# A local attention span of 232 keys in place of 256, ahead of two feed-forward layers

**Profiler page.** How to read it: one execution, slowest core, us unless ns; L and a number is a source line. 1 busy time by engine, 2 the same in 40 slices (tenths; PEclk the granted TensorE clock), 3 DMA queues, 4 the chain that set the end, 5 groups by cost and what they waited for, 6 DMA issues and landing times.

```text
span 471.0 us, 7456 instructions
## 1 busy us (share of the span) xinstructions
PE 462.9 (98%) x2734; PEld 379.4 (81%) x2734; DVE 397.5 (84%) x728; ACT 287.3 (61%) x500; POOL 92.1 (20%) x159
## 2 busy tenths in 40 slices
PE   7899999999999999999999999999999999999997
PEld 5677778778888888888888888888888888888887
DVE  6999988999999979898989899999588889675770
ACT  6999997756666566455555655554445645654451
POOL 5989950000000000000000000000193043010100
PEclk9999999999999999999999999999999999999999
DMA  8999865000000000000023433330500000011011
GB/s 304 351 353 329 313 235 182 1 0 1 0 1 0 0 1 1 1 0 0 2 89 94 152 92 91 111 106 29 180 0 24 22 24 24 0 46 45 1 45 47
DMA packets 13719, 38.79 MB, mean 82 GB/s; under 512 B 1776, under 2 KB 4464, under 8 KB 12528
## 3 DMA queue, kind: packets, MB, share of 16 engines
q1 hardware_dynamic: 11808, 32.45, 19.2%
q0 software_dynamic: 1296, 5.24, 3.8%
q10 hardware_dynamic: 576, 0.60, 0.4%
HBM read 35.13 MB, written 3.15 MB: 81 GB/s over the span
## 4 chain that ended last, share of the span: by engine, by line
PE 90%; DVE 6%; ACT 2%; DMA 1%; issue 0%; SPq 0%; DVEq 0%
PE ps L1572 8%; PE ps L1571 8%; PE ps L1570 8%; PE ps L1500 8%; PE ps L1502 8%; PE ps L1501 8%; PE ps L1635 4%; PE ps L1637 4%; PE ps L1463 4%; PE ps L1636 4%; PE ps L1426 4%; PE ps L1444 3%; PE ps L1645 3%; PE ps L1643 3%; PE ps L1644 3%; PE ps L1617 2%
## 5 line engine op out<-in xcount | busy, mean ns | idle before, releaser
L1500 PE MATMUL ps<-tok_hi,bank_a_hi 128*128 128x512 f32 x192 | 75.3, 392 | 0.8 <-DVE poly L1117 0.6
L1570 PE MATMUL ps<-gate_hi,bank_b_hi 128*128 128x512 f32 x192 | 74.8, 389 | 0.2 <-issue 0.2
L1502 PE MATMUL ps<-tok_hi,bank_a_lo 128*128 128x512 f32 x192 | 74.8, 389 | 0.0
L1501 PE MATMUL ps<-tok_lo,bank_a_hi 128*128 128x512 f32 x192 | 74.7, 389 | 0.0
L1571 PE MATMUL ps<-gate_lo,bank_b_hi 128*128 128x512 f32 x192 | 74.7, 389 | 0.0
L1572 PE MATMUL ps<-gate_hi,bank_b_lo 128*128 128x512 f32 x192 | 74.7, 389 | 0.0
L657 ACT ACTIVATE quad<-ps 128x1024 f32<-128x1024 f32 x23 | 23.7, 1029 | 51.2 <-DVE rest L1131 51.2
L582 ACT ACTIVATE probs<-negs,small 128x256 f32<-128x256 f32 (+1 forms) x96 | 45.9, 483 | 0.7 <-DVE small L953 0.4
L487 POOL TENSOR_SCALAR probs<-probs,small 128x256 f32<-128x256 f32 (+1 forms) x96 | 43.8, 472 | 9.4 <-DVE small L964 9.4
L1500 PEld LDWEIGHTS ps<-tok_hi,bank_a_hi 128*128 128x128 f32 x192 | 36.0, 188 | 9.3 <-DVE poly L1117 1.4
L660 ACT ACTIVATE absh<-ps,small 128x1024 f32<-128x1024 f32 x23 | 25.6, 1114 | 29.1 <-PE ps L1572 29.1
(11 more groups left out here) (175 smaller groups left out, 1013.3 us busy)
## 6 DMA issues: line engine op xcount, KB each, us to landing
v_sb<-in_v_win SPq DMA_DIRECT2D x8, 704.0 KB, 6.1
bank_a_raw<-in_w_in SPq DMA_DIRECT2D x4, 1024.0 KB, 8.3
bank_b_raw<-in_w_out SPq DMA_DIRECT2D x4, 1024.0 KB, 8.2
out_dram<-out_sb SPq DMA_DIRECT2D x11, 256.0 KB, 2.0
q_sb<-in_q_t SPq DMA_DIRECT2D x14, 192.0 KB, 4.6
k_sb<-in_k_win SPq DMA_DIRECT2D x7, 384.0 KB, 7.0
k_sb<-in_k_win SPq DMA_DIRECT2D x7, 320.0 KB, 5.1
bank_a_raw<-in_w_in SPq DMA_DIRECT2D x8, 256.0 KB, 2.7
```

The lines of the kernel that those rows point to most:

```text
L1500: pe.matmul(banks(bank, 1), bank_a_hi[:, f, ws], x_hi, start=(k == 0), stop=False)
L1501: pe.matmul(banks(bank, 1), bank_a_hi[:, f, ws], x_lo, start=False, stop=False)
L1502: mm = pe.matmul(banks(bank, 1), bank_a_lo[:, f, ws], x_hi, start=False, stop=(k == KT - 1))
L1570: pe.matmul(banks(4 + k, 1), bank_b_hi[:, f, ws], g_hi, start=first, stop=False)
```

**Starting point.**

| what | us |
|---|---|
| median of 3 runs (lowest, highest) | 473.94 (472.77, 474.53) |
| the profiled execution's own time | 472.8 |
| its span in the profile | 471.0 |
| PE busy over the span | 462.9 |
| stretch 25 to 40 (15.00 us), inside the attention: PE / DVE / ACT / POOL busy | 14.99 / 14.76 / 14.89 / 13.88 |
| same stretch: share of time in which the DMA engines are busy | 0.92 |
| stretch 12 to 25: share of time in which the DMA engines are busy | 0.99 |
| first two steps' scores start (PE) | 4.69 |
| scores of the third step start, after a wait for keys whose load was issued at 2.12 | 6.45 |

**Reference program.**

```python
batch, n_heads, seq, head_dim = (2, 8, 768, 64)
n_global, n_local = (8, 96)

scores = scale * np.matmul(q, k.transpose(0, 1, 3, 2))
rel = pos[:, None] - pos[None, :]
is_global = pos[None, :] < int(n_global)
is_local = (rel >= 0) & (rel < int(n_local))
keep = is_global | is_local
dist = np.where(is_global & ~is_local, float(n_local), np.abs(rel).astype(np.float32))
scores = scores + (-slopes[:, None, None] * dist[None, :, :])[None]
scores = np.where(keep, scores, -1000000000.0)
a = np.exp(scores - np.max(scores, axis=-1, keepdims=True))
a = a / (np.sum(a, axis=-1, keepdims=True) + 1e-09)
attn = np.matmul(a, v)                       # (2, 8, 768, 64), then laid out as (1536, 512)
...
h = x @ w_in                                 # 512 -> 2048, rational gate, then @ w_out back to 512
...
h = x @ w_in2                                # 512 -> 1024, softmax gate, normalisation, then @ w_out2
```

**Modification.** The span becomes 232 keys: 8 global, 96 of the left block, 128 own. The scores, bias, exponential and normalisation work on 232 columns. The probabilities are kept in tiles of 256 columns whose first 24 are zeros, set once, so that the transposes, the copies out of PSUM and the product with the values keep their shapes. The left values stay on their own partitions; the rows below are zeros (24 partitions, set once) and the global values (8 partitions). The layout in HBM is as before, so that a load of keys is cut into runs of 224 and of 8 columns, and a load of values into three DMAs. The general path can now serve fewer counts (a local window of up to 97 in place of 121 takes the fast path).

```diff
-WIN = 2 * P
-MAX_LOCAL = P - GLOBALS + 1
-KW = P + (BLOCKS - 1) * WIN
+BACK = 96
+PREV = GLOBALS + BACK
+WIN = PREV + P
+MAX_LOCAL = BACK + 1
+PACK = 2 * P
+GAP = PACK - WIN
+KW = P + (BLOCKS - 1) * PACK
+KEY_COLS = P + (BLOCKS - 1) * WIN
...
-    probs = [at(f"probs{i}", [P, 2, WIN], F32, w + i * SLICE) for i in range(PB)]
+    probs = at("probs", [P, PB, 2, PACK], F32, w)
...
+    def key_parts(b, pair_no, half):
+        blocks = KEY_BLOCKS[half]
+        dst = k_sb[b][:, P:KEY_COLS].rearrange("p (n c) -> p n c", c=WIN)[:, blocks]
+        src = k_win[b, pair_no][:, P:KW].rearrange("p (n c) -> p n c", c=PACK)[:, blocks]
+        return (dst[:, :, GLOBALS:WIN], src[:, :, PACK - WIN + GLOBALS:PACK]), (dst[:, :, 0:GLOBALS], src[:, :, 0:GLOBALS])
...
         def load_qk(b, pair_no, halves=(0, 1)):
             for half in halves:
-                for dst, src, part in ((q_sb, q_t, Q_COLS[half]), (k_sb, k_win, K_COLS[half])):
-                    sp.dma_start(dst[b][:, part], src[b, pair_no][:, part]).then_inc(qk_loaded[b][half], 16)
+                loaded = qk_loaded[b][half]
+                sp.dma_start(q_sb[b][:, Q_COLS[half]], q_t[b, pair_no][:, Q_COLS[half]]).then_inc(loaded, 16)
+                if half == 0:
+                    sp.dma_start(k_sb[b][:, 0:P], k_win[b, pair_no][:, 0:P]).then_inc(loaded, 16)
+                left_own, globals_ = key_parts(b, pair_no, half)
+                sp.dma_start(*left_own).then_inc(loaded, 16)
+                sp.dma_start(*globals_).then_inc(loaded, 16)
         def load_first_qk():
-            for part, loaded in ((slice(0, 2), first_loaded), (slice(2, 3), qk_loaded[0][0])):
-                q_part = slice(part.start * P, part.stop * P)
-                k_part = slice(max(WIN * part.start - P, 0), WIN * part.stop - P)
-                sp.dma_start(q_sb[0][:, q_part], q_t[0, 0][:, q_part]).then_inc(loaded, 16)
-                sp.dma_start(k_sb[0][:, k_part], k_win[0, 0][:, k_part]).then_inc(loaded, 16)
+            sp.dma_start(q_sb[0][:, Q_COLS[0]], q_t[0, 0][:, Q_COLS[0]]).then_inc(first_loaded, 16)
+            sp.dma_start(k_sb[0][:, 0:P], k_win[0, 0][:, 0:P]).then_inc(first_loaded, 16)
+            left_own, globals_ = key_parts(0, 0, 0)
+            sp.dma_start(*left_own).then_inc(qk_loaded[0][0], 16)
+            sp.dma_start(*globals_).then_inc(qk_loaded[0][0], 16)
         def load_v(b, pair_no):
-            sp.dma_start(v_sb[b][:], v_win[b, pair_no]).then_inc(v_loaded[b], 16)
+            src, left, kept = v_win[b, pair_no], slice(BLOCKS, 2 * BLOCKS - 1), slice(P - BACK, P)
+            sp.dma_start(v_sb[b][:, 0:BLOCKS], src[:, 0:BLOCKS]).then_inc(v_loaded[b], 16)
+            sp.dma_start(v_sb[b][kept, left], src[kept, left]).then_inc(v_loaded[b], 16)
+            sp.dma_start(v_sb[b][GAP:P - BACK, left], src[0:GLOBALS, left]).then_inc(v_loaded[b], 16)
...
-            act.activation(probs[pbuf][:, h, lo:WIN], negs[n % NB_NEGS][h][:, lo:WIN], ACT.Exp, scale=-1.0,
+            act.activation(probs[:, pbuf, h, GAP + lo:PACK], negs[n % NB_NEGS][h][:, lo:WIN], ACT.Exp, scale=-1.0,
...
+        dve.memset(probs[:].rearrange("p n h c -> p (n h) c")[:, :, 0:GAP], 0.0).then_inc(zeros_ready, 1)
+        for b in range(B):
+            dve.memset(v_sb[b][0:GAP, BLOCKS:2 * BLOCKS - 1], 0.0).then_inc(zeros_ready, 1)
...
-        of_globals = dist[:].rearrange("p (n c) -> p n c", c=P)[:, 0:3:2, 0:GLOBALS]
-        dve.scalar_tensor_tensor(of_globals, keyno[:], nl_col, of_globals, ALU.max, ALU.min).then_inc(dve_step, 1)
+        for i in range(2):
+            of_globals = dist[:, i * WIN:i * WIN + GLOBALS]
+            dve.scalar_tensor_tensor(of_globals, keyno[:], nl_col, of_globals, ALU.max, ALU.min).then_inc(dve_step, 1)
...
             if n == 0:
                 pe.wait_ge(first_loaded, 32)
-            if i % 3 == 0 and n or n == 2:
-                pe.wait_ge(qk_loaded[b][i // 3], 32 * pr + 32)
+            if n == 1 or i == 0 and n:
+                pe.wait_ge(qk_loaded[b][0], first_half_loaded(b, pr))
+            if i == 3:
+                pe.wait_ge(qk_loaded[b][1], QK_STEP[1] * (pr + 1))
...
-                kc = slice(WIN * i - P, WIN * i + P) if i else slice(0, P)
-                dst = scores_of(n, h)[:, 0 if i else P:WIN]
+                kc = slice(P + (i - 1) * WIN, P + i * WIN) if i else slice(0, P)
+                dst = scores_of(n, h)[:, 0 if i else PREV:WIN]
```

More of the change, by code:

```diff
@@ L84, in attention_feed_forwards @@
     tok_raw = at("tok_raw", [P, KT, T], F32, TOK_LO)
-    slot_bytes = 4 * (S + KW + (2 * BLOCKS - 1) * P)
+    slot_bytes = 4 * (S + KEY_COLS + (2 * BLOCKS - 1) * P)
     q_sb = [at(f"q_sb{b}", [P, S], F32, B_HI + b * slot_bytes) for b in range(B)]
-    k_sb = [at(f"k_sb{b}", [P, KW], F32, B_HI + b * slot_bytes + 4 * S) for b in range(B)]
-    v_sb = [at(f"v_sb{b}", [P, 2 * BLOCKS - 1, P], F32, B_HI + b * slot_bytes + 4 * (S + KW)) for b in range(B)]
+    k_sb = [at(f"k_sb{b}", [P, KEY_COLS], F32, B_HI + b * slot_bytes + 4 * S) for b in range(B)]
+    v_sb = [at(f"v_sb{b}", [P, 2 * BLOCKS - 1, P], F32, B_HI + b * slot_bytes + 4 * (S + KEY_COLS)) for b in range(B)]
     w = WORK
@@ L99, in attention_feed_forwards @@
     w += 4 * KB
-    probs = [at(f"probs{i}", [P, 2, WIN], F32, w + i * SLICE) for i in range(PB)]
+    probs = at("probs", [P, PB, 2, PACK], F32, w)
     w += PB * SLICE
-    probs_t = [at(f"probs_t{i}", [P, 2, 2 * WIN], F32, B_LO + 16 * KB + i * 2 * SLICE) for i in range(TB)]
+    probs_t = [at(f"probs_t{i}", [P, 2, 2 * PACK], F32, B_LO + 16 * KB + i * 2 * SLICE) for i in range(TB)]
     w = WORK + 22 * KB
@@ L113, in attention_feed_forwards @@
     warm = at("warm", [P, P], F32, B_LO + 16 * KB)
-    keyno = at("keyno", [P, 2, GLOBALS], F32, B_LO)
+    keyno = at("keyno", [P, GLOBALS], F32, B_LO)
     small = at("small", [P, 160], F32, WORK + 28 * KB + 512)
@@ L208, in turned_at @@
     def turned_at(n, r, first):
-        return banks(4 + r, 1)[:, n % 2 * WIN + first * D:n % 2 * WIN + (first + 1) * D]
+        return banks(4 + r, 1)[:, n % 2 * PACK + first * D:n % 2 * PACK + (first + 1) * D]
     def sem(name):
@@ L222, in attention_feed_forwards @@
     bias_ready, pool_bias = sem("bias_ready"), sem("pool_bias")
-    dve_step, dve_counts = sem("dve_step"), sem("dve_counts")
+    dve_step, dve_counts, zeros_ready = sem("dve_step"), sem("dve_counts"), sem("zeros_ready")
     qk_loaded = [[sem(f"qk_loaded{b}{half}") for half in range(2)] for b in range(B)]
@@ L275, in attention_feed_forwards @@
     Q_COLS = (slice(0, HALF), slice(HALF, S))
-    K_COLS = (slice(0, P + 2 * WIN), slice(P + 2 * WIN, KW))
+    KEY_BLOCKS = (slice(0, 2), slice(2, BLOCKS - 1))
+    QK_STEP, FIRST_QK, V_STEP = (64, 48), 32, 48
     AHEAD, SCORES_AHEAD, SUMS_AHEAD = 6, 8, 4
@@ L279, in attention_feed_forwards @@
     DONE_B0 = HEADS - BLOCKS
-    SETUP_STEPS, STEPS_PER_PAIR = 4, 2
+    SETUP_STEPS, STEPS_PER_PAIR = 5, 2
     WARM_UP = 7
@@ L312, in out_columns, with first_half_loaded @@
         return pr, slice(first, first + HALF)
+    def key_parts(b, pair_no, half):
[3 more added lines that the diff above has]
+        return (dst[:, :, GLOBALS:WIN], src[:, :, PACK - WIN + GLOBALS:PACK]), (dst[:, :, 0:GLOBALS], src[:, :, 0:GLOBALS])
+    def first_half_loaded(b, pair_no):
+        return QK_STEP[0] * (pair_no + 1) if b else FIRST_QK + QK_STEP[0] * pair_no
     def windowed(eng):
@@ L382, in _ @@
             for b in range(B):
-                for half in range(2):
-                    sp.wait_ge(qk_loaded[b][half], 32)
-                sp.wait_ge(v_loaded[b], 16)
+                sp.wait_ge(qk_loaded[b][0], first_half_loaded(b, 0))
+                sp.wait_ge(qk_loaded[b][1], QK_STEP[1])
+                sp.wait_ge(v_loaded[b], V_STEP)
             with sp.Fori(0, BLOCKS) as i:
@@ L391, in _ @@
                         sp.dma_start(fq[:], q_t[b, pr][:, bass.ds(i * P, P)]).then_inc(f_loaded, 16)
-                        own = k_win[b, pr][:, 0:KW - P].rearrange("p (n c) -> p n c", c=WIN)[:, :, 0:P]
+                        own = k_win[b, pr][:, 0:KW - P].rearrange("p (n c) -> p n c", c=PACK)[:, :, 0:P]
                         sp.dma_start(fk[:, 0:BLOCKS - 1, :], own).then_inc(f_loaded, 16)
@@ L429, in _ @@
                            pattern=[[-1, P]], channel_multiplier=1).then_inc(pool_const, 1)
-        pool.iota(rel[:, 0:WIN], pattern=[[-1, WIN]], base=P, channel_multiplier=1,
+        pool.iota(rel[:, 0:WIN], pattern=[[-1, WIN]], base=PREV, channel_multiplier=1,
                   allow_small_or_imprecise_dtypes=True).then_inc(pool_const, 1)
@@ L434, in _ @@
                   allow_small_or_imprecise_dtypes=True).then_inc(pool_const, 1)
-        pool.iota(keyno[:], pattern=[[0, 2], [1, GLOBALS]], base=0, channel_multiplier=0,
+        pool.iota(keyno[:], pattern=[[1, GLOBALS]], base=0, channel_multiplier=0,
                   allow_small_or_imprecise_dtypes=True).then_inc(pool_const, 1)
         pool.wait_ge(pool_const, 4)
```

(39 more changed lines are left out.)

**Forecast.** The prediction took the attention, the first 63 us, as bound by PE, with ACT and DVE as full beside it. It summed 473.94 - 1.5 + 0.5 to about 473.0 us, range 470.8 to 477.5.

**Outcome.** Slower: a run takes 0.65% more time than it did.

The changed kernel took 477.01 us (median of 6 runs, 475.6 to 477.73) beside 474.18 us (472.77 to 474.9) for the kernel before: a ratio of 1.0065, 95% interval 1.0044 to 1.0086. It is 3 us slower. The time lies in the range I gave, near its upper end, but I had forecast 1 us faster and put a chance of 0.27 on slower.

What follows compares the result with a forecast made beforehand.

Steps and rivals of the forecast that it cites:

- Saving by shorter rows: In the attention, 24 keys less save 1.6 us on PE, 1.6 on ACT, about 2 on DVE; 1.5 us taken off.
- Late start: At the attention's start, the second step needs the queue's third and fourth load; ACT pauses about 0.4 us.
- the load I took as a model: At the start, a load issued at the queue place of the second step's keys landed at about 6.45.
- Value load in three DMAs: Value loads in the attention: the sum held no term for splitting them.
- Short key packets: Rival, key reloads in the attention: 32-byte packets at 20 to 30 ns, about 2 us per group, near 478 us; slower 0.27.
- Extra DVE step and zeros: In the attention, one more small DVE step adds 0.1 us; zeros are set while DVE waits for the counts.

**Why the prediction was wrong.**

The changed kernel came out at 477.01 us, 0.65% slower; I had forecast 473.0, within 0.5%. The main cause is not in the arithmetic but in how the span of 232 is loaded: the second step's keys arrive late at the start (about 2 us), and the left values, loaded over 96 of the 128 rows, arrive late throughout (about 2.3 us). Against this stand 1.4 us saved. With these two loads put right, and the reloads of keys still cut into short runs, the kernel took 471.82 us, a ratio of 0.9974 to the kernel before. Ratios below are to that kernel too.

- **Saving by shorter rows: right.** I took 1.5 us from 24 columns less on each engine. With all loads dense, as before, the 232-column kernel took 471.74 us, ratio 0.9971, or 1.4 us.
- **Late start: right mechanism, mis-sized.** This is the step that failed first: "ACT, which ran from 6.08 without a gap [...], would pause for about 0.4 us". The new order of the first loads asks for queries of three blocks and 128 keys first, and the second step's keys after them. That order alone, put into the kernel before, cost 0.45% (475.78 us), 2.1 us; put into the all-dense kernel it cost 0.39%, 1.8 us. Two things were missed. I compared the landing of the keys, 6.45, with the time at which ACT runs dry; but scores, bias and row extreme lie between, 1.63 us from PE's start at 7.64 to the exponential at 9.27. And the keys landed 1.2 us later than the load I took as a model. The exponential of the second step came 2.4 us late, six times the term. The landing is not a fixed number: in the traces of six kernels with the very same first loads it let PE start between 6.8 and 7.8 us, and the exponential came 1.1 to 2.5 us late.
- **Value load in three DMAs: left out of the sum.** I put the split at nothing and gave no reason. The 96-row DMA moves 2560-byte packets in 147 ns where 128-row loads of that size take 102, the queue moves fewer bytes, and PE waits for values (1.8 us, in three waits). Values in two DMAs over all 128 rows gave a ratio of 1.0018 in place of 1.0065, one DMA 1.0015: 2.2 to 2.4 us, with about 1.2 of uncertainty. In the kernel before, a value load in parts of 128, 96 and 32 rows cost 0.58% by itself. Leaving out the 8-row load did not clearly help (1.0054). The Trainium skill (SBUF — State Buffer, section "Door 1: The DMA port swizzle") states that 64 rows reach only 8 of 16 SBUF ports and 128 rows all 16. One run fits this: with left values as two 64-row loads the packets took 171 ns and the kernel 480.97 us. But its list of ports puts rows 32 to 127, the load of the change, on all 16 ports, eight of them with twice as many rows as the others, so that a count of ports alone does not explain the 147 ns. The mechanism stays open; what the runs show is that left values loaded over 96 or 64 rows a DMA took longer per packet than over 128, and that beside short key runs the kernel got slower with them.
- **Short key packets: the rival I named, with the wrong price.** I feared 20 to 30 ns for each 32-byte packet and a kernel near 478 us. They take 9 ns. The rows I had could have said so: in the kernel before, the 576 packets of the other hardware queue took 28 us in all, and at 130 ns per 3 KB its 0.60 MB account for 26 of them, which leaves under 10 ns for each of the 320 smallest. Key runs alone, in the kernel before, gave 0.9998, no cost at all. Beside the value load in parts, leaving out the reload of the global keys gave back 0.3%, which is little more than the uncertainty. That the measured time lies close to the feared 478 us is luck: the late keys and values came by another way.
- **Extra DVE step and zeros: right.** The zeros were set before the counts came, and the kernel that keeps the zeros of the probabilities and the extra step has the full gain.

Added up, -1.4 us for the rows, +1.8 to 2.1 for the order and +2.2 to 2.4 for the values make +2.6 to 3.1, and 0.65% of 474.18 is 3.1. But the two losses are not independent. With the values already whole, putting the start right gave 1.9 us (1.0015 to 0.9974). With the values still in parts it gave 1.2 us (1.0065 to 1.004), which is not clear of the uncertainty, and PE waited longer for values and for reloaded keys instead.

One point stays open. With dense keys the same three value DMAs cost nothing measurable (0.9974), though their packets took 127 ns. In the kernel before, at 256 keys and with a part of 32 rows in place of the one of 8, they cost 0.58%. The share of the engines' time that the queue took was 86.0% in the first and 92.1% in the second, but key runs with whole values reached 90.2% at no cost, so that this share does not say alone when a load comes late. What does was not measured.

**What to carry to other kernels.**

Before a load is cut to save bytes, count what its packets cost at the rate of the shape they will have: here left values over 96 or 64 partitions took 1.4 to 1.7 times as long per packet as over 128, and not loading 24 rows that nobody reads made the kernel 2.2 to 2.4 us slower. At a start that is bound by loads, write down for each step the landing of its last input plus all the work up to the engine that sets the pace, and compare that with the moment at which this engine runs dry. Of a pause of 1.9 us there, 1.8 reached the end of a 474 us kernel, and of one of 2.5 us, 2.1. When a queue is loaded through the whole stage, do not expect an earlier start to be worth its full length before the later loads come in time.

**What the runs showed of the hardware that I had not expected.**

- A packet of 32 bytes from HBM to SBUF took 9 ns and one of 896 bytes 41 ns, beside 102 for 2560 and 121 for 3072 in the kernel before. The 4,736 of 32 bytes in the first 55.5 us took 43 us in all, under 3 us for each of the 16 engines.
- Loads over fewer partitions slow their neighbours as well: with 64-row value loads on the queue, weight packets of 8192 bytes took 426 ns in the median, with two 128-row ones 309.
- Cutting the value load of the kernel before into parts of 128, 96 and 32 rows raised the share of the engines' time that the hardware queue took in the first 65 us from 82.6% to 92.1% with 1,100 packets more, and PE waited 2.1 us for values. Cutting its keys into short runs raised it to 90.2% with 8,400 packets more, and PE's matmuls waited for no values.
